# Gates of the first two token tiles from seven products of quarters, the output's steps split in halves between them

**Profiler page.** The page is one execution under the profiler, slowest core; times in us unless marked ns, Lnnn a source line. Parts: engine busy times, 40 slices in busy tenths (PEclk is TensorE's granted clock), DMA queues, the critical chain, the costliest instruction groups (busy, mean ns, idle before and its releaser), DMA issues.

```text
span 544.8 us, 9344 instructions
## 1 busy us (share of the span) xinstructions
PE 538.7 (99%) x3700; PEld 441.1 (81%) x3700; DVE 196.4 (36%) x307; ACT 155.6 (29%) x267; POOL 34.2 (6%) x37
## 2 busy tenths in 40 slices
PE   8999999999999999999999999999999999999997
PEld 6888877777788888888888888788888888888885
DVE  5567455676443323222535443421221221221221
ACT  5443223242333222222434342311112111131111
POOL 2232321221000000000000000000000000000000
PEclk9999999999999999999999999999999999999999
DMA  8998752341210000000122300000002000020002
GB/s 291 330 400 287 239 180 98 137 154 65 96 58 20 0 1 0 1 0 1 39 77 78 116 1 1 1 1 0 1 0 78 0 0 0 0 78 0 1 0 77
DMA packets 20034, 39.59 MB, mean 73 GB/s; under 512 B 3088, under 2 KB 3096, under 8 KB 20000
## 3 DMA queue, kind: packets, MB, share of 16 engines
q1 hardware_dynamic: 17520, 31.46, 16.6%
q10 hardware_dynamic: 2448, 7.62, 4.1%
q0 software_dynamic: 32, 0.00, 0.0%
HBM read 33.83 MB, written 5.25 MB: 72 GB/s over the span
## 4 chain that ended last, share of the span: by engine, by line
PE 98%; DVE 0%; ACT 0%; issue 0%; DVEq 0%
PE hid L735 18%; PE hid L736 17%; PE hid L737 17%; PE acc L735 14%; PE acc L736 13%; PE acc L737 13%; PE hid L767 1%; PE hid L794 1%; PE hid L781 1%; PE hid L805 1%; PE hid L827 1%; PE acc L805 0%; PE acc L794 0%; PE acc L846 0%; DVE g_lo L580 0%
## 5 line engine op out<-in xcount | busy, mean ns | idle before, releaser
L735 PE MATMUL hid<-xy_hi,wa_hi 128*128 128x512 f32 (+1 forms) x384 | 150.3, 392 | 0.0
L736 PE MATMUL hid<-xy_lo,wa_hi 128*128 128x512 f32 (+1 forms) x384 | 149.5, 389 | 0.0
L737 PE MATMUL hid<-xy_hi,wa_lo 128*128 128x512 f32 (+1 forms) x384 | 149.4, 389 | 0.0
L485 ACT ACTIVATE g<-hid 128x512 f32<-128x512 f32 (+1 forms) x72 | 43.1, 598 | 269.8 <-PE hid L737 269.8
L735 PE MATMUL acc<-g_hi,wb 128*128 128x512 f32 x286 | 112.2, 392 | 0.2 <-DVE g_lo L580 0.2
L736 PE MATMUL acc<-g_lo,wb 128*128 128x512 f32 x286 | 111.4, 390 | 0.0
L737 PE MATMUL acc<-g_hi,wb 128*128 128x512 f32 x286 | 111.3, 389 | 0.0
L735 PEld LDWEIGHTS hid<-xy_hi,wa_hi 128*128 128x128 f32 x384 | 72.1, 188 | 15.4
L737 PEld LDWEIGHTS hid<-xy_hi,wa_lo 128*128 128x128 f32 x384 | 72.1, 188 | 15.1
L736 PEld LDWEIGHTS hid<-xy_lo,wa_hi 128*128 128x128 f32 x384 | 72.1, 188 | 14.7
L652 DVE TENSOR_TENSOR g<-g,hid 128x512 f32<-128x512 f32 (+1 forms) x48 | 33.0, 687 | 107.0 <-ACT g L485 106.9
(11 more groups left out here) (88 smaller groups left out, 283.0 us busy)
## 6 DMA issues: line engine op xcount, KB each, us to landing
stage<-weights SPq DMA_DIRECT2D x72, 256.0 KB, 4.1
w_out_place<-attn ACTq DMA_DIRECT2D x12, 512.0 KB, 5.0
outT<-stage SPq DMA_DIRECT2D x11, 256.0 KB, 2.2
x_hi_place<-attn SPq DMA_DIRECT2D x4, 512.0 KB, 8.0
w_dram<-x_lo_place SPq DMA_DIRECT2D x8, 256.0 KB, 5.6
w_out_place<-attn SPq DMA_DIRECT2D x4, 512.0 KB, 8.8
stage<-w_dram SPq DMA_DIRECT2D x8, 256.0 KB, 2.7
x_lo_place<-attn SPq DMA_DIRECT2D x2, 512.0 KB, 7.9
```

The lines of the kernel that those rows point to most:

```text
L485: nc.scalar.mul(g[:, n % 2, :], source, factor).then_inc(scaled, 1)
L735: nc.tensor.matmul(out, w_hi, a_hi, start=first, stop=False)
L736: nc.tensor.matmul(out, w_hi, a_lo, start=False, stop=False)
L737: return nc.tensor.matmul(out, w_lo, a_hi, start=False, stop=final)
```

**Timings so far.**

- time, median of 3 (us): 547.75 (547.17 to 547.94)
- the profiled execution's own time (us): 546.78
- its span (us): 544.8
- TensorE (PE) busy: 538.7 us, 99% of the span, 3700 matmuls
- share of PE in the chain that ended last: 98%
- VectorE (DVE) busy: 196.4 us, 36%
- ScalarE (ACT) busy: 155.6 us, 29%
- GpSimd (POOL) busy: 34.2 us, 6%; its 128x512 multiplications 1041 to 1769 ns
- granted TensorE clock: 1.0

**Task.**

```python
attn = _attn_ref(q, k, v, lam)            # decayed attention in blocks of 64, B=2, H=8, S=768, D=64
x = attn.transpose(0, 2, 1, 3).reshape(1536, 512)
h = x @ w_in                              # 512 -> 2048
y = np.maximum(0.01 * h, h) @ w_out       # 2048 -> 512
a = y @ w1                                # 512 -> 1024
b = y @ w2                                # 512 -> 1024
out = ((a * b) @ w3) @ w_out2             # 1024 -> 1024 -> 512; the kernel multiplies w3 by w_out2 first
```

**Modification.** The gates of token tiles 0 and 1 are computed together. For each f, w1's and w2's column tiles and the two halves of the contraction make four quarters A11 to A22 (two 128 x 128 tiles each), and the two halves of y by two token tiles make B11 to B22. Seven products of quarters (six matmuls each), of these or of sums S1 to S4 and T1 to T4, take the place of eight. GpSimd makes the sums, ScalarE and VectorE split them, and VectorE combines the products in an order that shares banks. `y_step(2, 15)` and then the steps `out_step(0, f)` are cut in two halves (six matmuls each) and put around the sixth product. Only two sets of w1/w2 tiles fit now, so for token tile 2 each tile is loaded and split a second time ("again"). The output steps of token tile 1 run all eight together without gates between them. The outputs are copied to `x_hi_place` (`place_of_out`) in place of `stage`. Loops of the gate stage are written out.

```diff
+A11, A12, A21, A22, S1, S2, S3, S4 = range(8)
+B11, B21, B22, T1, T2, T3, T4 = range(7)
...
+X_BANKS, Y_BANK, Z_BANKS = [3, 1, 0], 2, [0, 3, 1]
+GATE_BANKS = [(0, 2), (1, 3)]
+SPLIT_T = {10: [0, 1], 11: [2, 3], 13: [4], 14: [5, 6], 15: [7]}
...
+            pool.wait_ge(y_split, CREDIT_ACC + 2 * KD_TILES)
+            for row in range(2):
...
+                pool.wait_ge(hid_ready, 2 * F1 + 7 + row)
+                nc.gpsimd.tensor_tensor(t1, b12, b11, ALU.subtract).then_inc(t_made, 1)
+                nc.gpsimd.tensor_tensor(rest_1, b12_lo, b11_lo, ALU.subtract).then_inc(t_made, 1)
...
+                tiles = [stage[:, (w + i) % STAGE, :].rearrange("p (a c) -> p a c", a=2) for i in range(2)]
+                a11, a12, a21, a22 = [tile[:, i, :] for tile in tiles for i in range(2)]
...
+                if f < 2:
+                    pool.wait_ge(hid_ready, 2 * F1 + FIRST_SET + SET * (f + 1))
+                else:
+                    pool.wait_ge(z_ready, 2 * (f - 1))
+                for i in range(2):
+                    pool.wait_ge(staged[(w + i) % STAGE], 16 * ((w + i) // STAGE + 1))
+                nc.gpsimd.tensor_tensor(s_1, a21, a22, ALU.add).then_inc(s_made, 1)
+                nc.gpsimd.tensor_tensor(s_3, a11, a21, ALU.subtract).then_inc(s_made, 1)
+                pool.wait_ge(s_made, 4 * f + 1)
+                nc.gpsimd.tensor_tensor(s_2, s_1, a11, ALU.subtract).then_inc(s_made, 1)
+                pool.wait_ge(s_made, 4 * f + 3)
+                nc.gpsimd.tensor_tensor(s_4, a12, s_2, ALU.subtract).then_inc(s_made, 1)
...
+                elif kind == "again" and f < 2:
+                    act.wait_ge(z_ready, 2 * (F2 - 1 + f))
+                elif kind == "again":
+                    act.wait_ge(hid_ready, N1 + f - 1)
...
+                act.wait_ge(x_ready, 2 * f + 1)
+                nc.scalar.copy(s1, bank(X_BANKS[f % 3])).then_inc(s1_copied, 1)
+                for _ in range(2):
+                    weight_hi(w)
+                    w += 1
+                if f + 1 < F2:
+                    s_hi(f + 1)
+                if f == 0:
+                    round_y(2)
+                round_gated(N1 + f, g0_ready, f, g[:, f % 2, :])
+            copy_gate(0)
+            round_gated(N1 + F2, g1_ready, 0, g1(0))
+            copy_out(0)
+            for f in range(1, F2):
+                round_gated(N1 + F2 + f, g1_ready, f, g1(f))
+                if f == 1:
+                    for _ in range(2):
+                        weight_hi(w)
+                        w += 1
+            round_gated(N1 + 2 * F2, gate_ready, 0, g[:, 0, :])
+            copy_out(1)
+            for f in range(1, F2):
+                copy_gate(f)
+                round_gated(N1 + 2 * F2 + f, gate_ready, f, g[:, f % 2, :])
+                if f + 1 < F2:
+                    for _ in range(2):
+                        weight_hi(w)
+                        w += 1
...
+                x_bank, y_bank, z_bank = bank(X_BANKS[f % 3]), bank(Y_BANK), bank(Z_BANKS[f % 3])
+                if f > 0:
+                    dve.wait_ge(g1_ready, f)
+                dve.wait_ge(s1_copied, f + 1)
+                dve.wait_ge(y_ready, 3 * f + 1)
+                nc.vector.tensor_tensor(u2, y_bank, s1, ALU.add).then_inc(y_used, 1)
+                for _ in range(2):
+                    weight_lo(w)
+                    w += 1
+                dve.wait_ge(y_ready, 3 * f + 2)
+                nc.vector.tensor_tensor(u3, y_bank, s1, ALU.add).then_inc(y_used, 1)
+                dve.wait_ge(y_used, 3 * f + 2)
+                dve.wait_ge(z_ready, 2 * f + 1)
+                nc.vector.tensor_tensor(u3, z_bank, u3, ALU.add).then_inc(z_used, 1)
+                if f + 1 < F2:
+                    s_lo(f + 1)
+                dve.wait_ge(y_ready, 3 * f + 3)
+                nc.vector.tensor_tensor(s1, y_bank, s1, ALU.add).then_inc(y_used, 1)
+                dve.wait_ge(y_used, 3 * f + 3)
+                dve.wait_ge(x_ready, 2 * f + 2)
+                nc.vector.tensor_tensor(g[:, f % 2, :], s1, x_bank, ALU.mult).then_inc(g0_ready, 1)
+                if f == 0:
+                    y_lo(2)
+                dve.wait_ge(z_ready, 2 * f + 2)
+                nc.vector.tensor_tensor(u2, z_bank, u2, ALU.add).then_inc(z_used, 1)
+                dve.wait_ge(z_used, 2 * f + 2)
+                nc.vector.tensor_tensor(g1(f), u2, u3, ALU.mult).then_inc(g1_ready, 1)
+                split_hidden(N1 + f)
...
+            gate(0)
+            for f in range(F2):
...
+            split_gated(N1 + 2 * F2, g[:, 0, :])
+            for f in range(1, F2):
+                gate(f)
+                split_gated(N1 + 2 * F2 + f, g[:, f % 2, :])
+                if f + 1 < F2:
+                    for _ in range(2):
+                        weight_lo(w)
+                        w += 1
...
-            def gates(n, f):
-                t = (n - N1) // F2
-                pe.wait_ge(g_ready, n + 1)
-                project(hid[:, f % 2, 0, :], 2 * f, t)
-                project(hid[:, f % 2, 1, :], 2 * f + 1, t).then_inc(hid_ready, 1)
-            def accumulate(n, f, slot, steps, bank_free):
+            def gate(f, i):
+                pe.wait_ge(split_done, CREDIT_SPLIT + PLACE["again", 2 * f + i] + 1)
+                return project(bank(GATE_BANKS[f % 2][i]), set_slot(f, i), NT - 1)
...
-            pe.wait_ge(split_done, CREDIT_SPLIT + NW)
-            pe.wait_ge(g_ready, N1 + CREDIT_G)
-            gates(N1, 0)
-            pe.wait_ge(y_split, CREDIT_ACC + KD_TILES * NT)
-            with pe.Fori(0, NT - 1) as t:
-                for f in range(F2):
-                    gates(N1 + F2 * t + f + 1, (f + 1) % F2)
-                    out_step(t, f)
...
+            def small_product(out, f, left, i, first):
+                for row in range(2):
+                    slot, col = set_slot(f, left // 2), 2 * (left % 2) + row
+                    w_hi, w_lo = wa_hi[:, slot, col, :], wa_lo[:, slot, col, :]
+                    a_hi, a_lo = right(i, row)
+                    nc.tensor.matmul(out, w_hi, a_hi, start=first and row == 0, stop=False, skip_group_check=True)
+                    nc.tensor.matmul(out, w_hi, a_lo, start=False, stop=False, skip_group_check=True)
+                    last = nc.tensor.matmul(out, w_lo, a_hi, start=False, stop=row == 1, skip_group_check=True)
+                return last
+            pe.wait_ge(y_split, CREDIT_ACC + 2 * KD_TILES)
+            for f in range(F2):
+                x_bank, y_bank, z_bank = bank(X_BANKS[f % 3]), bank(Y_BANK), bank(Z_BANKS[f % 3])
+                pe.wait_ge(split_done, CREDIT_SPLIT + PLACE["w12", 2 * f + 1] + 1)
+                if f > 1:
+                    pe.wait_ge(z_used, 2 * (f - 1))
+                small_product(x_bank, f, A11, B11, True).then_inc(x_ready, 1)
+                pe.wait_ge(s_split, 2 * f + 1)
+                if f == 0:
+                    pe.wait_ge(t_split, 6)
+                else:
+                    pe.wait_ge(y_used, 3 * f)
+                small_product(y_bank, f, S2, T2, True).then_inc(y_ready, 1)
+                if f > 0:
+                    pe.wait_ge(g0_ready, f)
+                small_product(z_bank, f, S1, T1, True).then_inc(z_ready, 1)
+                pe.wait_ge(s1_copied, f + 1)
+                small_product(x_bank, f, A12, B21, False).then_inc(x_ready, 1)
+                pe.wait_ge(s_split, 2 * f + 2)
+                pe.wait_ge(t_split, 7)
+                pe.wait_ge(y_used, 3 * f + 1)
+                small_product(y_bank, f, S3, T3, False).then_inc(y_ready, 1)
+                def half_step(parts):
+                    if f == 0:
+                        y_step(2, F1 - 1, parts)
+                    elif f + 1 < F2:
+                        out_step(0, f - 1, parts)
+                half_step(range(2))
+                if f + 1 == F2:
+                    pe.wait_ge(y_split, CREDIT_ACC + KD_TILES * NT)
+                    pe.wait_ge(z_used, 2 * (F2 - 1))
+                    gate(0, 0)
+                pe.wait_ge(t_split, 8)
+                pe.wait_ge(y_used, 3 * f + 2)
+                small_product(y_bank, f, A22, T4, False).then_inc(y_ready, 1)
+                half_step(range(2, KD_TILES))
+                pe.wait_ge(z_used, 2 * f + 1)
+                small_product(z_bank, f, S4, B22, False).then_inc(z_ready, 1)
+            out_step(0, F2 - 2)
+            pe.wait_ge(y_used, 3 * F2)
+            gate(0, 1).then_inc(hid_ready, 1)
+            out_step(0, F2 - 1)
+            for f in range(F2):
+                out_step(1, f)
+            pe.wait_ge(g0_ready, F2)
+            pe.wait_ge(z_used, 2 * F2)
             for f in range(F2 - 1):
-                gates(N1 + F2 * (NT - 1) + f + 1, f + 1)
+                if f > 0:
+                    pe.wait_ge(gate_ready, f)
+                gate(f + 1, 0)
+                gate(f + 1, 1).then_inc(hid_ready, 1)
                 out_step(NT - 1, f)
```

(212 more changed lines are left out.)

30 lines of the change are left out of this document (27 added, 3 removed).

**Predicted.** TensorE, busy 99% of the span, was taken to bound the kernel. From 547.75 us, less 10.9 for matmuls, plus 7.0 for waits and 0.3 for seams, came 544.1 us, range 540.5 to 547.5.

**Effect.** New time over old: 0.9889, so faster.

| | before | after |
|---|---|---|
| time, median (us) | 547.46 (547.12 to 547.94, 4 runs) | 541.33 (541.10 to 541.92, 4 runs) |
| profiled execution's own time / span (us) | 546.78 / 544.8 | 541.92 / 540.1 |
| PE busy (us), instructions | 538.7, 3700 | 529.1, 3652 |
| DVE / ACT / POOL busy (us) | 196.4 / 155.6 / 34.2 | 264.9 / 172.0 / 94.2 |

The ratio of the times is 0.9889, 95% interval 0.9872 to 0.9906: 6.1 us less. The forecast was 544.1 us with a range of 540.5 to 547.5, made from the median of the first three runs of the kernel before, 547.75 us.

The account below looks back on a forecast made before the run.

Parts of the forecast that it names:

- TensorE's matmul count: Rounds of seven products for token tiles 0 and 1: 48 matmuls fewer at 0.227 us each, worth 10.9 us.
- A new wait in token tile 2: TensorE waits for split weights behind the next gate's work: 1.15 us with restart, for each of six gates, 7 us.
- 3.94 us from the last gate matmul to the next one: Token tile 2: ScalarE's copy, then multiply, round, rest and the weight's rest, added start to start with the last operation's 0.69.
- 2.95 us of work: Token tile 2: out_step(2, f), 2.72 us, plus 0.23, after which TensorE's next matmul would have started.
- the restart: Token tile 2: an estimated addition at each TensorE wait, raising it from 1.0 to 1.15 us.
- the time from the last gate matmul to ScalarE's copy: Token tile 2: first step of the wait's chain, put at 0.63 us from start to start.
- seams around token tile 1's output steps: Around token tile 1's output steps: a few tenths more lost, entered as 0.3 us.
- The way to slower: Seven-product rounds: VectorE, held up by its queue or GpSimd, costs 0.6 us a round, 5 us, giving 549 us; slower: 0.12.
- the tightest read: Seven-product rounds: the fifth product's bank, read before the sixth product, needs 0.63 plus 0.69 us; the half step gives 1.36.

**Why the change gains, and why less than it could.**

**The main cause is TensorE's matmul count.** The kernel went from 547.46 to 541.33 us, ratio 0.9889. TensorE is busy 98 to 99% of the span, and seven products of quarters in place of eight take 48 matmuls away (3700 to 3652). Each is worth 0.227 us from start to start, 10.9 us in all. The forecast argued this, and it was right: putting 48 matmuls back by making the first product twice cost 10.77 us in the late part of the trace, from ScalarE's last scaling of hidden units for y to its last copy of the output.

**A new wait in token tile 2 takes more than half of it back.** The forecast named it: weights are split a second time there, behind the gate's own copy, product, rounding and rest, while TensorE has only 12 matmuls to do. The trace shows it six times, ended each time by VectorE's rest (the low part) of a weight. The proof is the reorder: with both engines splitting the weights ahead of the gate's work, the period of a gate fell from 9.19 to 8.16 us, what its 36 matmuls need, and the kernel took 535.24 us. With ScalarE's part alone moved it took 541.20 us, and VectorE took the rests at the same point behind the gate's work as before, so VectorE's order is what bound it there; VectorE's part alone was not moved.

**Its size was the term that was off.** The forecast added up 3.94 us from the last gate matmul to the next one, set 2.95 us of work against it, and with 0.15 us for the restart had 1.15 us a wait, 7.0 us in all; measured were 1.02 and 6.1 us. One step of the chain was 0.2 us too long: the time from the last gate matmul to ScalarE's copy was read as 0.63 us from a loop, while the changed kernel has that code written out, where it is 0.43 us (475.53 to 475.96). The kernel before with its loops written out shows 0.42 us too. Against this, the way from VectorE's last read to TensorE's next matmul was left out of the sum: the rest of the weight starts at 478.56 and, at 0.69 us, ends near 479.25, and TensorE starts at 479.39, 0.14 us later. So 3.94 - 0.20 + 0.14 = 3.88 us is close to the measured 479.39 - 475.53 = 3.86. The restart, an estimate without a row behind it, measured 0.11 us.

**A gain that the forecast missed.** It added 0.3 us for seams around token tile 1's output steps; the waits of the new kernel show none. Instead two small waits of the old kernel went away: before the last step for y, and before the last output step. Both are seen in the kernel before, the first in its matmuls:
```profile
341.59 0.39 PE L737 MATMUL acc<-g_hi,wb 128*128 128x512 f32 x1
342.14 0.47 PE L735 MATMUL acc<-g_hi,wb 128*128 128x512 f32 x1 [0.16 <-DVE g_lo L580]
342.45 0.39 PE L736 MATMUL acc<-g_lo,wb 128*128 128x512 f32 x1
```
and the second in a weight load:
```profile
538.12 0.19 PEld L951 LDWEIGHTS acc<-g_hi,wb 128*128 128x128 f32 x1 [0.33 <-ACT g_hi L491]
```
In the new order five of the first seven products stand before the last step for y, and its wait is gone: from 341.59 to 342.45 are 0.86 us where two distances are 0.45, so it cost 0.4 us. The second was taken away by itself: the kernel before with its loops written out starts that step without a pause, and its late part is 0.23 us shorter. In the late part the kernel with the weights split first is 11.52 us shorter than the kernel before, 0.6 us more than 48 matmuls, and these two waits make up just that.

**The balance.** In the late part: -10.9 for the matmuls, +6.1 for six waits, -0.6 for the old ones, -5.4; measured -5.29 (201.92 to 196.63 us). The medians differ by 6.1 us, the interval reaching from 5.1 to 7.0. No trace shows the further 0.8 us: the two profiled executions differ by 4.9 us (546.78 and 541.92), and before the late part the changed kernel's is 0.7 us later (339.96 against 339.29), where executions of one and the same order of work differ by up to a microsecond. Against the kernel before's 15 later runs, median 547.18 us, the difference is 5.9 us. Whether any of the 0.8 us belongs to the change stays open. The forecast's gain of 3.6 us was short by 0.9 us in the new waits, 0.3 us in the seams, 0.6 us in the old waits and that remainder.

**The way to slower did not happen.** It held that VectorE, delayed by its queue or GpSimd, would stall every one of the eight rounds of seven products. VectorE is 72% busy there (44.00 of 61.00 us), 8.8 us a round where the forecast had 8.3, but TensorE never pauses. The forecast saw the tightest read, of the fifth product's bank before the sixth overwrites it, as just fitting, 1.32 us in 1.36. It takes 1.12 us (from the last matmul's start at 398.01 to 399.13) and the sixth product starts after 1.59 (399.60), since one more distance of 0.23 us belongs to the room. GpSimd does slow VectorE, as the view of lines of the changed kernel shows for five rounds (busy us, mean ns | idle before):
```profile
L748 DVE TENSOR_TENSOR g_lo<-g,g_hi 128x512 fp32r<-128x512 f32 x5 | 6.2, 1230 | 0.0
...
L912 DVE TENSOR_TENSOR x_hi_place<-hid,x_hi_place 128x512 f32<-128x512 f32 x5 | 3.5, 692 | 1.3 <-PE hid L1188 1.3
```
and its timelines:
```profile
392.38 1.28 POOL L525 TENSOR_TENSOR w_in_lo_place<-stage 128x256 f32<-128x256 f32 x1
392.97 1.23 DVE L748 TENSOR_TENSOR g_lo<-g,g_hi 128x512 fp32r<-128x512 f32 x1
...
429.69 0.68 DVE L748 TENSOR_TENSOR g_lo<-g,g_hi 128x512 fp32r<-128x512 f32 x1
```
The gate's rest, from two tiles in SBUF and with GpSimd at work beside it, takes 1230 ns; once GpSimd's sums are done it takes 0.68 us (at 429.69). The operation that reads a PSUM bank stays at 692 ns. GpSimd pays as well: its second sum takes 1.28 us here, started just behind a VectorE operation of the same kind (L933, at 392.36) that kept its 692 ns, and 0.74 us in the first round, where VectorE was reading a PSUM bank beside it. Doubling GpSimd's sums still left the time at 541.68 us. The Trainium skill, "GPSIMD Engine Reference", section "Specifications", says that GpSimd's way to SBUF is shared with VectorE and contended by VectorE instructions with two SBUF inputs; these rows agree. The half step before the sixth product is what makes the room: with the whole step put behind that product, TensorE waited seven times and the kernel took 549.42 us.

**What to carry to other kernels.**

When a bottleneck engine's work is cut, look for the places where its remaining work now has to cover a chain it did not have to cover before, and add that chain start to start, from rows whose code has the form (loop or written out) that the new kernel will have. Then order the helper engines by when their results are needed: work that depends on nothing recent, such as splitting the next weights, goes ahead of the work that has just been released. Here that order alone was worth as much as the change itself.

**What the runs showed of the hardware.**

In the kernel before, its loops cost latency from engine to engine: 0.63 us from a matmul's start to ScalarE's, against 0.42 with the same code written out, and 0.91 against 0.63 us from ScalarE's start to VectorE's. The kernel's time was the same (547.18 and 547.09 us), since TensorE waited for neither except once, for 0.2 us. A wait of TensorE cost about 0.1 us more than its gap, at full clock: 1.02 us against 0.91 in token tile 2, and 1.13 against 1.03 with the output's step put whole; the first matmul after it is followed after 0.31 us, not 0.23.
